# Last-chunk state update dropped, and the first expert's weight remainders moved, in an attention, dense and experts kernel

### What is the reference?

```python
# q, k, v: (4, 8, 768, 48); beta: (4, 8, 768)
for t in range(S):
    kt, vt, bt = k_n[:, :, t], v[:, :, t], beta[:, :, t, None]
    y[:, :, t] = einsum('bhd,bhde->bhe', q[:, :, t], state)
    v_old = einsum('bhde,bhd->bhe', state, kt)
    state = state + bt[..., None] * einsum('bhd,bhe->bhde', kt, vt - v_old)
x = y as (3072, 384)
h = x @ w_in                       # (384, 2048)
x = (h * tanh(softplus(h))) @ w_out
P = exp(x @ w_gate - max)          # 8 experts
for _ in range(8):                 # rows, then columns
    P /= P.sum(1) + 1e-9; P /= P.sum(0) + 1e-9; P *= N / E
for e in range(8):                 # w1 (384, 1024), w2 (1024, 384)
    out += P[:, e:e+1] * (maximum(x @ w1[e], 0) @ w2[e])
```

### What was edited?

In the last chunk the state update B4 is left out on TensorE and on VectorE, and the semaphore counts of the odd banks follow. The first expert's first half has its 6 weight pieces split at other times: pieces 0 to 2 at slices 6 to 8 of the dense layer's last block, as before, and pieces 3 to 5 behind it (slice DF + 2 is the third of the three drain steps that follow the last block), where GpSimd waits for the last x_lo before it forms the remainders. The remainders of the first expert's second half are formed by VectorE, one at the start of each following step, instead of by GpSimd.

```diff
--- before.py
+++ after.py
@@ -167,8 +167,20 @@
         def f_count(c, w, bank, kind, g):
             return nth(c, w, len(F_USES[bank % 2]), F_USES[bank % 2].index((kind, g // 2)))
 
+        def last_chunk(c):
+            return isinstance(c, int) and c == C - 1
+
+        def b_uses_before(c, w, bank):
+
+            uses = B_USES[bank % 2]
+            if last_chunk(c):
+                kept = [u for u in uses if u[0] != "B4"]
+                return c * (W * len(uses)) + w * len(kept), kept
+            return c * (W * len(uses)) + (w * len(uses)), uses
+
         def b_count(c, w, bank, kind, g):
-            return nth(c, w, len(B_USES[bank % 2]), B_USES[bank % 2].index((kind, g // 2)))
+            earlier, uses = b_uses_before(c, w, bank)
+            return earlier + (uses.index((kind, g // 2)) + 1)
 
         def on_vector(step, g):
 
@@ -449,7 +461,7 @@
                     dve.wait_ge(B_filled[even], b_count(c, w, even, "B3", g))
                     y = Y[g // 2][:, 4 * (g % 2):4 * (g % 2) + 4, :]
                     nc.vector.tensor_tensor(y, y, cols4(O_bank[even]), ALU.add).then_inc(B_drained[even], 1)
-                if name == "B4":
+                if name == "B4" and not last_chunk(c):
 
                     dve.wait_ge(B_filled[odd], b_count(c, w, odd, "B4", g))
                     for b in range(2):
@@ -552,7 +564,7 @@
                     if not (isinstance(c, int) and c == C - 1 and w == W - 1):
                         pe.wait_ge(F_drained[i], f_count(*after(c, w), i, "F2", 2 + g))
                     if not (isinstance(c, int) and c == 0 and w == 0):
-                        pe.wait_ge(B_drained[i], nth(c, w, len(B_USES[i % 2]), -1))
+                        pe.wait_ge(B_drained[i], b_uses_before(c, w, i)[0])
 
                 if name == "B1":
 
@@ -591,7 +603,7 @@
 
                     for gg in (2 * g, 2 * g + 1):
                         pe.wait_ge(B_drained[2 * (gg % 2)], b_count(c, w, 2 * (gg % 2), "B3", gg))
-                    pe.wait_ge(B_drained[2 * g + 1], b_count(c, w, 2 * g + 1, "B4", 2 + g))
+                    pe.wait_ge(B_drained[2 * g + 1], b_count(c, w, 2 * g + 1, "B2" if last_chunk(c) else "B4", 2 + g))
                     y = Y[g][:].rearrange("p h d -> p (h d)")
                     for m in range(MC):
                         last = nc.tensor.transpose(O_bank[2 * g + 1][:, m * P:(m + 1) * P], y[:, m * P:(m + 1) * P], ident)
@@ -719,8 +731,8 @@
                 nc.scalar.activation(rec[i][:], rec[i][:], ACT.Exp, scale=-1.0).then_inc(rec_ready, 1)
             if isinstance(tb, int) and tb == 0 and AHEAD + f < len(pieces):
                 split(AHEAD + f)
-            if isinstance(tb, int) and tb == NB - 1:
-                extra(f)
+            if isinstance(tb, int) and tb >= NB - 1:
+                extra((tb - NB + 1) * FC + f)
             if f == LAG - 1 and past(tb, f, LAG)[0]:
 
                 for m in range(MC):
@@ -840,8 +852,8 @@
     PIECES = NB
     PW = 2 * GW // PIECES
     SH = 1
-    FIRST = (6, 7, 8, 10, 11, 12)
     DF = F1 // P
+    FIRST = {6: [0], 7: [1], 8: [2], DF + 2: [3, 4, 5]}
     assert FC == TC == 4 and NB % RB == 0 and DF >= 16
 
     with ExitStack() as ctx:
@@ -1007,7 +1019,7 @@
             dense.pool(pool)
             for i in range(PIECES):
                 if i % (PIECES // 2) == 0:
-                    pool.wait_ge(*dense.w2_read(DF // 2 if i else DF // 4))
+                    pool.wait_ge(*(dense.x_split(NB - 1) if i else dense.w2_read(DF // 4)))
                 split(0, 0, i)
 
             def step(e, g, tb):
@@ -1019,7 +1031,7 @@
                         if 1 <= slot - 2 <= ROUNDS:
                             pool.wait_ge(csum_ready, slot - 2)
                             nc.gpsimd.partition_all_reduce(col[:, 1, :], col[:, 0, :], P, RADD).then_inc(call_ready, 1)
-                if not last_group(e, g):
+                if not last_group(e, g) and not (first(e) and g == 0):
                     split(e + g, 1 - g, tb)
 
             run(step)
@@ -1039,8 +1051,8 @@
                 if f == 0:
                     act.wait_ge(gate_loaded, 16)
                     nc.scalar.copy(gate[:, :, 0, :], gate_in[:].rearrange("p (m e) -> p m e", m=MC)).then_inc(ghi_ready, 1)
-                if f in FIRST:
-                    split(0, 0, FIRST.index(f))
+                for i in FIRST.get(f, []):
+                    split(0, 0, i)
 
             dense.act(act, prepare)
 
@@ -1157,8 +1169,19 @@
                 if 1 <= slot - 2 <= ROUNDS:
                     rows(slot - 2)
 
+            def split(i):
+
+                dve.wait_ge(whi_ready, PIECES + i + 1)
+                cols = slice(i * PW, (i + 1) * PW)
+                nc.vector.tensor_tensor(w[1][1][:, cols], stage[:, cols], w[1][0][:, cols].bitcast(F32),
+                                        ALU.subtract).then_inc(wlo_ready, 1)
+
             def step(e, g, tb):
                 n = steps_before(e, g, tb)
+                if first(e) and g == 0 and tb > 0:
+                    split(tb - 1)
+                if first(e) and g == 1 and tb == 0:
+                    split(PIECES - 1)
                 for j in range(FC):
                     dve.wait_ge(hi_ready, n * FC + j + 1)
                     nc.vector.scalar_tensor_tensor(out=r[1][:, j, :], in0=h_bank[j][:], scalar=0.0,
```

### What did one profiled run look like?

One profiled execution on the slowest core, in us unless ns is written; L12 is line 12 of the kernel. 1 busy time (PEld: TensorE's weight loads), 2 busy tenths in 40 slices (PEclk: granted clock), 3 DMA queues, 4 the chain that ended last, 5 costly groups with the idle time before them and its releaser, 6 DMA issues.

```text
span 2522.2 us, 38123 instructions
## 1 busy us (share of the span) xinstructions
PE 2454.2 (97%) x15288; PEld 2068.8 (82%) x15288; DVE 1294.9 (51%) x2423; ACT 874.8 (35%) x1900; POOL 430.3 (17%) x350
## 2 busy tenths in 40 slices
PE   6999899989999999899999999999999999999999
PEld 5889888878888878788888888888888888888887
DVE  5766557668777774533333333333333333333344
ACT  5867567846666651111111111111111111111111
POOL 7665556400000010100000000000000000000000
PEclk8988789989999999999999999999999999999999
DMA  1110010021000001101101101011011011011013
GB/s 61 44 44 23 23 44 23 17 71 31 0 0 0 13 16 30 41 12 47 42 13 46 42 13 42 13 46 42 9 51 42 9 46 42 14 46 42 17 26 71
DMA packets 59020, 79.11 MB, mean 31 GB/s; under 512 B 37600, under 2 KB 38368, under 8 KB 56928
## 3 DMA queue, kind: packets, MB, share of 16 engines
q1 hardware_dynamic: 54400, 63.33, 8.2%
q10 hardware_dynamic: 4464, 13.50, 1.6%
HBM read 71.81 MB, written 5.01 MB: 30 GB/s over the span
## 4 chain that ended last, share of the span: by engine, by line
PE 74%; DVE 3%; issue 2%; ACT 0%; DMA 0%; POOL 0%; DVEq 0%; ACTq 0%; POOLq 0%
PE ex_h L52 37%; PE ex_y L52 37%; DVE de_hg L770 1%; DVE de_en L757 0%; DVE de_g_lo L750 0%; ACT de_g_hi L703 0%; DVE de_en L755 0%; DMA de_stage<-w_in 0%; DVE de_w_lo L739 0%; POOL ex_w_lo L1004 0%; DVE x_lo L779 0%; DVE ex_term L1120 0%; DVE ex_row L1084 0%; DVE ex_acc L1134 0%; POOL ex_col L1021 0%
## 5 line engine op out<-in xcount | busy, mean ns | idle before, releaser
L1164 DVE SCALAR_TENSOR_TENSOR ex_r_lo<-ex_h,ex_r_hi 128x512 fp32r<-128x512 f32 x384 | 264.6, 689 | 930.9 <-ACT ex_r_hi L1054 930.9
L1054 ACT ACTIVATE ex_r_hi<-ex_h 128x512 fp32r<-128x512 f32 x384 | 230.0, 599 | 1294.2 <-PE ex_h L52 1294.2
L52 PE MATMUL ex_y<-ex_r_hi,ex_w_hi 128*128 128x512 f32 x1152 | 449.0, 390 | 6.7 <-POOL ex_w_lo L1004 6.7
L52 PE MATMUL ex_y<-ex_r_hi,ex_w_lo 128*128 128x512 f32 x1152 | 448.8, 390 | 0.0
L52 PE MATMUL ex_y<-ex_r_lo,ex_w_hi 128*128 128x512 f32 x1152 | 448.8, 390 | 0.0
L52 PE MATMUL ex_h<-x_hi,ex_w_hi 128*128 128x512 f32 x1152 | 448.4, 389 | 0.0
L52 PE MATMUL ex_h<-x_lo,ex_w_hi 128*128 128x512 f32 x1152 | 448.4, 389 | 0.0
L52 PE MATMUL ex_h<-x_hi,ex_w_lo 128*128 128x512 f32 x1152 | 448.3, 389 | 0.0
L1004 POOL TENSOR_TENSOR ex_w_lo<-ex_stage,ex_w_hi 128x512 fp32r<-128x512 f32 x96 | 123.9, 1290 | 1680.7 <-ACT ex_w_hi L1036 1645.2
L52 PEld LDWEIGHTS ex_y<-ex_r_hi,ex_w_hi 128*128 128x128 f32 x1152 | 216.6, 188 | 52.1 <-POOL ex_w_lo L1004 7.1
L52 PEld LDWEIGHTS ex_h<-x_hi,ex_w_hi 128*128 128x128 f32 x1152 | 216.5, 188 | 45.2 <-issue 0.2
(11 more groups left out here) (134 smaller groups left out, 3347.6 us busy)
## 6 DMA issues: line engine op xcount, KB each, us to landing
ex_stage<-w_exp SPq DMA_DIRECT2D x15, 1536.0 KB, 6.4
ex_pb<-p_rows SPq DMA_DIRECT2D x90, 256.0 KB, 3.4
at_qT<-q_t ACTq DMA_DIRECT2D x10, 512.0 KB, 4.2
at_v_in<-v ACTq DMA_DIRECT2D x11, 384.0 KB, 3.2
at_k_in<-k ACTq DMA_DIRECT2D x10, 384.0 KB, 4.7
out<-ex_stage SPq DMA_DIRECT2D x60, 64.0 KB, 1.9
de_stage<-w_in SPq DMA_DIRECT2D x8, 384.0 KB, 3.3
de_stage<-w_out SPq DMA_DIRECT2D x8, 384.0 KB, 3.2
```

The costliest lines, as they stand in the source:

```text
L52: return nc.tensor.matmul(out, lhsT, rhs, start=start, stop=stop)
L1054: nc.scalar.activation(r[0][:, j, :], h_bank[j][:], ACT.Relu).then_inc(hi_ready, 1)
L1164: nc.vector.scalar_tensor_tensor(out=r[1][:, j, :], in0=h_bank[j][:], scalar=0.0, in1=r[0][:, j, :].bitcast(F32), op0=ALU.max, op1=ALU.sub ...
```

### What were the times without the change?

| what | before |
|---|---|
| time, median of 3 runs | 2526.39 us (2525.36 to 2532.54) |
| profiled execution: its time, its span | 2523.98 us, 2522.2 us |
| TensorE matmul busy | 2454.2 us (97%) |
| VectorE, ScalarE, GpSimd busy | 1294.9 (51%), 874.8 (35%), 430.3 us (17%) |
| mean granted TensorE clock | 0.973 |
| granted clock, 1040 to 1045, 1050 to 1055, 1060 to 1070 us | 1.00, 0.50, 1.00 |
| VectorE busy, 1000 to 1020 us | 11.66 of 20 us |

### Did it help?

Run time went down by 0.73%.

The changed kernel took 2507.56 us (median of 8 runs, 2505.06 to 2517.18), the kernel before 2526.44 us beside it (median of 8, 2521.26 to 2532.54). The ratio is 0.9927 with a 95% interval of 0.9913 to 0.9941, which is 15 to 22 us less. The profiled execution of the changed kernel took 2505.06 us with a span of 2503.3 us, 18.9 us under the span before.

What follows compares the result with a forecast made beforehand. TensorE, 97% busy, bounds the kernel, so only its gaps and slow stretches can be won. The terms 3.6 + 1.5 + 1.0 + 9.4 = 15.5 us off 2526.4 give 2511 us, between 2506 and 2518 us.

Steps and rivals of the forecast that it cites:

- the stall between the first expert's two halves: Seam in the first expert: VectorE takes GpSimd's splits at about 0.69 us each, removing the whole stall; 9.4 us off.
- The tail of attention: End of the last chunk: without its 16 state products the transposes follow B3 at once; 3.6 us off.
- The first half of the last chunk: Attention's last chunk, first half: dropping 16 state products woven between merge steps gives 1 to 2 us, summed as 1.5.
- The dense layer's end: Three of GpSimd's six weight splits move behind, cutting TensorE's 1.6 us wait for low halves; 1.0 us off.
- The strongest way to the other side: Dense end: late splits and VectorE's extra operations idle TensorE to half clock; 2528 us; within 0.3% 0.09, slower 0.02.

### Why was the prediction right?

The forecast was 2511 us, 15.5 us less, by a sum of four gains; the kernel took 2507.56 us, 18.9 us less. The largest term was right in mechanism and in size, and so was the tail of attention. Of the two small terms one was 1.0 us too large and one 1.9 us too small, and that these partly cancel is luck.

- **The main cause: the stall between the first expert's two halves, put at 9.4 us.** TensorE waited there for the sixth weight remainder, which GpSimd formed late; VectorE now forms it in time, in 0.68 us where 0.69 had been taken. The gain measured 9.4 us: from the first expert matmul to ScalarE's last ReLU ahead of the second half (its 28th), the time fell from 117.7 to 108.4 us. With the remainders back on GpSimd it was 118.4 us again, and with this part alone on the old kernel 108.3 us. Reading the cost from the distance of the last two of these ReLUs (13.44 us, where others stand 4.08 us apart) and not from the printed wait (6.68 us) was what made it right: the matmul behind the stall started 6.8 us late, and the 12 matmuls from there on ran mostly at the half clock of 1.2 GHz, which cost another 2.5 us. The reason given, GpSimd turning between subtractions and all-reduces, holds too: it needed 18.3 us a block where TensorE needs 16.3, and with the same work in half as many turns it caught up and the stall cost only 2.6 us. But moving all six remainders was more than it took. With only the sixth on VectorE the time was 108.4 us as well. With only the sixth on GpSimd the stall cost 0.6 us, so nearly all of the 9.4 us was lateness that GpSimd had gathered over the blocks before.
- **The tail of attention, put at 3.6 us.** In the two traces the last second half shortens by 3.4 us, and over all profiles with and without the state update by 3.8 us, from a mean of 14.9 us (14.2 to 15.5) to one of 11.2 us (10.2 to 11.7). It is 3.8 us, too, between profiles whose clock fell equally long after the half's first U (15.5 against 11.7 us), so 3.8 is the better figure. The gap to the first dense matmul was 0.6 us shorter besides (6.5 to 5.9 us), which the forecast did not have; a run with the state update in place had 6.0 us there, so that this is no sure effect of the change.
- **The first half of the last chunk, put at 1.5 us.** It gave 0.5 us. The term assumed that products taken out of a woven merge step shorten the chain by most of their time. The step did shorten by 1.7 us, and the next one grew by 1.2 us. Moving one of the two groups of transposes into the freed place did not change the sum, and what sets it is not known.
- **The dense layer's end, put at 1.0 us.** This was the mis-sized term on the other side: it gave 2.9 us. Two things were off. TensorE's printed waits of 1.6 us go entirely, since they only arose once more than three of GpSimd's subtractions had each stretched VectorE's slice from 3.9 to 4.9 us. And a stall costs more than is printed: a wait printed as 0.55 us set the starts of the matmuls back by 0.78 us. Of the difference 0.16 us come from where the print counts, which is from the modelled end of a matmul that lasts 0.39 us while the next would start after 0.227 us, and 0.07 us from the late start of the matmul behind. ScalarE's casts had no part in it; with them early and only the subtractions late the dense layer took 405.3 us, as in the changed kernel.
- **The strongest way to the other side** was that the late splits and VectorE's extra work would stall TensorE at the dense end. It did not happen: TensorE waits for nothing between 870 and 1050 us.

The stretches that the change reaches add up to 16.8 us between the two first traces (0.5 + 3.4 + 0.6 + 2.9 + 9.4). The other 2.1 us lie ahead of the last chunk, in code that is the same in both, and a second profile of the changed kernel was 7.3 us slower there than the first. The medians differ by 18.9 and, in a later session, by 19.6 us, within the 15 to 22 us of the interval; whether a microsecond or two of that is more than the stretches show stays open.

A kernel with the first two dense weight loads started inside attention, and ScalarE's table loaded behind its first cast, took 2503.73 us beside 2507.45 us; from the end of attention to the first dense matmul it needed 2.2 us in place of 5.6.

### What carries over to other kernels?

Look at the engine that prepares data for TensorE as a queue. Where its time per block is longer than TensorE's, it falls further behind with each block, and the last item before the seam meets the whole of it; here the fifth was still 11 us early, and moving the sixth alone was enough. Cost a stall by the distance between two marks that repeat, on either side of it, not by the idle time that is printed. And when work is taken out of a woven step, measure what the whole group of steps loses, since here the next step took back 1.2 of 1.7 us.

### What did the runs show of the hardware?

- **The two long stalls cost clock, the short one did not.** Stalls of 6.7 and 6.9 us were followed by 12 and 14 matmuls at a granted clock of 0.50 (1.2 GHz) and cost 9.4 and 10.0 us; one of 2.3 us left the clock at 1.00 and cost 2.6 us. The clock fell 5.0 us into the one long stall and 2.7 us into the other, and came back 5.2 and 6.1 us after the matmuls had resumed.
- **A turn on GpSimd between the elementwise subtraction and the all-reduce takes 5.8 to 7.6 us of idle**, both ways, as often as it happens; between two all-reduces there were 2.9 us, and those were spent waiting for VectorE. The Trainium skill, "GPSIMD Engine Reference", section "Instruction dispatch", gives about 6 us for loading code on the first call of a newly loaded kernel, with no instruction of its own in the profile; here every turn pays as much, which fits with a load at each, and no run shows the load itself.
- **A GpSimd subtraction held up a VectorE multiplication with both inputs in SBUF.** The 128x512 float32 multiplication took 0.68 us alone, 1.67 us when a 1.29 us subtraction had started 0.17 us ahead of it, and 1.39 us when it had started 0.46 us ahead. Both ended some 0.55 us behind the end of the subtraction, however early they had started.
- **The granted clock of one and the same code differs from run to run.** Ahead of the last chunk the profiles differ by up to 11.7 us (476.3 to 488.0); between 100 and 200 us the granted clock was 0.88 in the first profile of the changed kernel and 0.83 in that of the kernel with the state update back. From the dense layer on no two runs of the same code differ by more than about half a microsecond.
